# A fused attention and mixture-of-experts kernel: first loads split by head, early expert slots reordered, nine register reads moved

## The chip, the cores and the metric

The kernel runs on one core of a Trainium2 chip. Its time is that of the device in microseconds (us), and lower is better. The core has five engines with instruction streams of their own: TensorE (PE, with PEld for its weight loads), VectorE (DVE), ScalarE (ACT), GpSimd (POOL) and SyncE (SP), which mostly issues DMAs. A `q` behind an engine's name (PEldq, SPq) is its sequencer, which issues instructions, reads registers and waits on semaphores.

## The reference, cut to what matters

Three stages feed one another. All is in float32.

```python
scores = scale * q @ k.T                       # 4 batches x 8 heads, 576 x 576, head size 64
attn   = softmax(where(block_i >= block_j, scores, -1e9)) @ v
x      = attn as 2304 tokens x 512
h      = x @ w_in                              # 512 -> 1024
ln     = layernorm(h * softmax(h)) * g_ln
x      = ln @ w_out                            # 1024 -> 512
e_idx  = argmax(x @ w_gate)                    # 8 experts
out[mask] = gate * sigmoid(x @ w_output_gate)[e] * (relu(x[mask] @ w1[e]) @ w2[e])
```

## The kernel before, in words

Every float32 product is made of three products of rounded halves: high x high, high x low and low x high. ScalarE or VectorE makes the high half by a cast, and VectorE or GpSimd the low half by a subtraction. Each engine's instruction order is written out by hand, and semaphores tie the orders together.

**Attention** works on 16 pairs of heads. For each pair SP loads keys and queries twice, into partitions 0 to 63 and 64 to 127 (`load_heads`: two transfers of 288 KB each). `high_k` (ScalarE) scales and rounds the keys and `low_k` (VectorE) makes their low half. `high_q` (VectorE) rounds the queries, and the upper 64 partitions are then replaced by the low half, for pair 0 by VectorE and later by GpSimd (`low_q`). The semaphores `k_split` and `q_split` say that this is done. SP waits for `k_split` and then `q_split` of pair 0 before it loads keys and queries of pair 1 into the same raw buffers. Scores of a pair are made in six units, L0, M0, D, C, L1 and M1; L0 and M0 use head 0 alone, L1 and M1 head 1, D and C both. On VectorE `row_max` gives each unit's maxima and `low` the low half of its transposed probabilities; ScalarE has the exponentials.

**The dense stage** follows, and routes each of 18 tiles' rows to a region of its expert in DRAM.

**The expert stage** has 27 slots of 128 rows, of which a table computed on VectorE says what each holds: 18 are always used, and the nine behind them may be skipped (their row is then `DUMP`). For slot s TensorE runs

```python
turn_h(s)            # L1573: 8 transposes of the hidden tile, PSUM ct_ps
slot_up(s + 1)       # L1558: 24 products into sh_ps
turn_x(s + 2)        # L1528: 4 transposes of the gathered rows
slot_down(s)         # L1590: 24 products into sy_ps
```

ScalarE makes `relu`, the high halves (`x_high`, `h_high`), the scaling by the gate (`slot_scale`, which frees `sy_ps` by `y_scaled`) and the high halves of the next expert's weights (`weight_highs`, L1100, four chunks at a time). VectorE makes the low halves (`x_low`, `h_low`, and `w_lows`, L1262). `ht_hi` and `ht_lo`, the halves of the turned hidden tile, exist once. `w_raw` is the buffer of raw weights. The first slots are special. Slots 0 and 1 begin while the table is still being computed, with `first_up` (L1613) and `first_down` (L1627) in their place; the rows of slots 2 and 3 are loaded by DMAs that ScalarE's queue issues once the table has them. `tabled` counts the table's steps, and 37 (`TABLED`) is its end. Slots 4 to 15 are a loop of three turns; slots 16 to 26 are written out behind it.

A sequencer reads a table word with `read` (`value_load`): L817 for a slot number held in a register, L819 and L821 for a fixed one. On TensorE `row_of(s)` reads, for s from 18 on, the row that says if the slot is used, and keeps it in a register. All nine are read between the loop and slot 16.

Of the kernel before, what the change touches and what calls it, by code (L numbers as in the profile page):

```python
# [13 lines left out]
F32 = mybir.dt.float32  # L14
# [8 lines left out]
P = 128  # L23
# [27 lines left out]
def attention(nc, qT, kT, v, w_in, w_out, g_ln, xT, win_hi, win_lo, wout_hi, wout_lo, const, s_ps, ffn):  # L51


    with ExitStack() as ctx:
# [6 lines left out]
        def sem(name):  # L61
            return ctx.enter_context(nc.semaphore("att_" + name))
# [38 lines left out]
        consts = sem("consts")  # L101
        q_high, k_high = sem("q_high"), sem("k_high")
# [49 lines left out]

        block = ctx.enter_context(nc.Block())

        @block.sync
        def _(sp):
# [31 lines left out]
            load_heads(k_raw, kT, 0, k_in)  # L188
            load_heads(q_raw, qT, 0, q_in)
# [105 lines left out]
        def _(act):  # L295
# [27 lines left out]
            def high_k(i, b):  # L323
                act.wait_ge(k_in, 32 * (i + 1))
                nc.scalar.mul(k_hi[:, b], k_raw[:, :].rearrange("p (h s) -> p h s", h=2), HD ** -0.5).then_inc(k_high, 1)
# [33 lines left out]
            high_k(0, 0)  # L359
# [19 lines left out]
        def _(dve):  # L379
# [22 lines left out]
            def high_q(i, b):  # L402
                dve.wait_ge(q_in, 32 * (i + 1))
                v.tensor_copy(q_st[:, b], q_raw[:, :].rearrange("p (h s) -> p h s", h=2)).then_inc(q_high, 1)
# [26 lines left out]
            def pair(p, b):  # L431
# [17 lines left out]
                if back:  # L449
# [4 lines left out]
            high_q(0, 0)  # L454
            dve.wait_ge(q_high, 1)
            v.tensor_tensor(q_st[HD:P, 0], q_raw[HD:P, :].rearrange("p (h s) -> p h s", h=2),
                            q_st[HD:P, 0].bitcast(F32), ALU.subtract).then_inc(q_split, 1)
            low_k(0, 0)
# [14 lines left out]
        def _(pe):  # L473
# [4 lines left out]
            def score_unit(u, p, b):  # L478
                if not has(p):
                    return  # L480
                if u == "L0":
                    pe.wait_ge(q_split, p + 1)
                    pe.wait_ge(k_split, p + 1)
# [142 lines left out]
EARLY = 2  # L626
# [35 lines left out]
def solu_and_experts(nc, w_gate, w1, w2, w_raw, routed, out, xT, win_hi, win_lo, wout_hi, wout_lo, table, const, exp_w,  # L662
# [8 lines left out]
    with ExitStack() as ctx:  # L671
# [334 lines left out]
        def _(act):  # L1006
# [117 lines left out]
            relu(1)  # L1124
            slot_scale(0, 0, first=True)
            h_high(1)
# [10 lines left out]
            slot_scale(1, 1, first=True)  # L1137
            weight_highs(1, W1_CHUNKS)
            relu(2)
            x_high(3, 1)  # L1140
            weight_highs(1, W2_CHUNKS)
            weight_highs(2, W1_CHUNKS)
            for s in range(EARLY, UNROLL):
                slot(s, s)
# [7 lines left out]
        def _(dve):  # L1152
# [259 lines left out]
            x_low(2, 2)  # L1412
            w_lows(1, W1_CHUNKS)
            x_low(3, 3)
            w_lows(1, W2_CHUNKS)
            w_lows(2, W1_CHUNKS)
            for s in range(EARLY, UNROLL):
                slot(s, s)
# [7 lines left out]
        def _(pe):  # L1426
# [151 lines left out]
            def slot_down(s):  # L1578
                row = row_of(s)

                def products():
                    e, par = read(pe, 0, s, E - 1, row is None), read(pe, 1, s, 1, row is None)
                    if not (type(s) is int and s == 0):
                        pe.wait_ge(y_scaled, s)
                    pe.wait_ge(ht_lo_ready, s + 1)
                    pe.wait_ge(low, CHUNKS * e + CHUNKS)
                    for k in range(FC):
                        c, n = k // 2, k % 2
                        for a, (hs, ws) in enumerate(((ht_hi, w2_hi), (ht_hi, w2_lo), (ht_lo, w2_hi))):
                            done = t.matmul(sy_ps[:, :], hs[:, k * P:(k + 1) * P],  # L1590
                                            ws[:, bass.ds(par, 1), c, n * D:(n + 1) * D],
                                            start=(k == 0 and a == 0), stop=(k == FC - 1 and a == 2))
                    done.then_inc(sy_ready, 1)

                if_used(row, products, sy_ready, y_scaled, s)
# [55 lines left out]
            first_down(0, range(0, FC))  # L1651
            turn_h(1)
            first_down(1, range(0, 4))
            pe.wait_ge(tabled, TABLED)
            turn_x(2, 2)
            first_down(1, range(4, FC))
            slot_up(2, 0)
            turn_x(3, 3)
# [5 lines left out]
            for s in range(TILES, SLOTS):  # L1664
                row_of(s)
# [73 lines left out]
```

## Time and profile before

| | |
|---|---|
| time of 3 runs, median (lowest to highest) | 798.43 us (797.18 to 799.51) |
| time of the profiled execution | 799.39 us |
| its span, first to last instruction | 797.3 us |
| mean granted TensorE clock | 0.979 of full speed |
| busy: VectorE, ScalarE, GpSimd | 59%, 49%, 30% of the span |

The span is what the profile's times count from; the execution's own time is 2.1 us longer. A busy share is a mean over stages with different limits, so it is the chain of work and the idle times at the changed places that have to be read. The granted clock has two levels here, 0.50 (1.2 GHz) and 1.00 (2.4 GHz); a stretch with both shows a value between them.

### The profile page before, as it was taken

The numbers are of one execution on the slowest core, as the hardware profiler recorded it, in microseconds if no ns is written. First come the engines' busy times: TensorE is split into PE (matmuls) and PEld (weight loads), VectorE is DVE, ScalarE is ACT, GpSimd is POOL, SyncE is SP. The second block draws the span as 40 slices with busy tenths as digits, with TensorE's granted clock in tenths as the row PEclk, the third lists the DMA queues.
The fourth block names the chain that finished last, engine by engine and source line by source line (L and its number), as shares of the span: only waits on it lengthen the run. The fifth ranks groups of instructions, "written<-read, shape, count | busy, mean of one in ns | idle before, by whom it ended". The sixth has DMA issues, their size and how long they took to land.

```text
span 797.3 us, 15311 instructions
## 1 busy us (share of the span) xinstructions
PE 731.8 (92%) x4211; PEld 617.3 (77%) x4212; DVE 469.5 (59%) x1148; ACT 388.5 (49%) x830; POOL 241.9 (30%) x249
## 2 busy tenths in 40 slices
PE   3899999999998999999999999889999899989971
PEld 3788888888886888888888877668888788878851
DVE  3778878787865675757575764653411471515124
ACT  2678788887872224332323243254422562616236
POOL 1666657575654222442222211000100100000002
PEclk9999999999999999999999999999999999999985
DMA  6363645546302330211000001863710393615310
GB/s 161 95 167 96 152 115 131 136 117 150 89 18 103 126 133 14 79 47 45 13 27 13 27 14 54 311 239 129 264 54 26 92 328 114 213 65 199 100 41 5
DMA packets 36711, 85.77 MB, mean 108 GB/s; under 512 B 5232, under 2 KB 9328, under 8 KB 36656
## 3 DMA queue, kind: packets, MB, share of 16 engines
q1 hardware_dynamic: 32112, 73.81, 31.0%
q0 software_dynamic: 3680, 9.75, 3.2%
q10 hardware_dynamic: 864, 1.59, 0.5%
q8 instruction: 22, 0.36, 0.2%
q14 instruction: 33, 0.27, 0.1%
HBM read 69.04 MB, written 18.44 MB: 110 GB/s over the span
## 4 chain that ended last, share of the span: by engine, by line
PE 60%; DVE 3%; ACT 3%; issue 2%; ACTq 0%; POOL 0%; DVEq 0%; POOLq 0%
PE score_ps L1558 13%; PE score_ps L1590 13%; PE ffn_y_ps L1470 13%; PE score_ps L1435 10%; PE ffn_ct_ps L1459 2%; PE ffn_ct_ps L1573 2%; PE ffn_g_ps L1485 2%; PE score_ps L1613 1%; PE score_ps L1627 1%; PE score_ps L1528 1%; PE ffn_g_ps L1479 1%; ACT moe_ht_hi L1084 1%; ACT moe_hid L1080 1%; ACT w_hi L1100 1%; DVE w_raw L1175 0%
## 5 line engine op out<-in xcount | busy, mean ns | idle before, releaser
L994 POOL DMA_INDIRECT out<-moe_y,moe_token x27 | 30.1, 1113 | 261.5 <-ACT moe_y L1090 261.0
L1252 DVE TENSOR_TENSOR moe_ht_lo<-ffn_ct_ps,moe_ht_hi 128x1024 fp32r<-128x1024 f32 x27 | 33.0, 1223 | 86.0 <-ACT moe_ht_hi L1084 86.0
L392 DVE TENSOR_REDUCE att_neg_max<-score_ps 128x1 f32<-128x512 f32 (+3 forms) x112 | 57.9, 541 | 37.7 <-PE score_ps L497 21.5
L311 ACT CAST att_pt_hi<-att_t_ps 128x512 fp32r<-128x512 f32 (+2 forms) x128 | 58.0, 479 | 44.3 <-PE att_t_ps L521 39.2
L399 DVE TENSOR_TENSOR att_pt_lo<-att_t_ps,att_pt_hi 128x512 fp32r<-128x512 f32 (+2 forms) x128 | 66.5, 540 | 1.8 <-ACT att_pt_hi L311 1.4
L1558 PE MATMUL score_ps<-w_hi,moe_x_hi 128*128 x152 | 62.3, 410 | 4.1 <-DVE w_lo L1262 2.1
L1262 DVE TENSOR_TENSOR w_lo<-w_raw,w_hi 128x1024 f32 x48 | 55.6, 1220 | 17.3 <-ACT w_hi L1100 16.2
L1590 PE MATMUL score_ps<-w_hi,moe_ht_hi 128*128 x152 | 62.2, 409 | 2.4 <-DVE moe_ht_lo L1252 2.2
L502 PE MATMUL score_ps<-att_k_hi,att_q_st 128*128 128x512 f32 (+3 forms) x128 | 51.3, 402 | 12.9 <-DVE att_k_lo L408 12.2
L958 POOL DMA_INDIRECT routed<-ffn_row,ffn_place_u x18 | 18.8, 1044 | 139.8 <-DVE ffn_place_u L1239 123.3
L1080 ACT ACTIVATE moe_hid<-score_ps 128x1024 f32<-128x1024 f32 x27 | 27.8, 1030 | 68.1 <-PE score_ps L1558 61.8
L1590 PE MATMUL score_ps<-w_lo,moe_ht_hi 128*128 x152 | 60.7, 399 | 0.0
L1590 PE MATMUL score_ps<-w_hi,moe_ht_lo 128*128 x152 | 60.6, 398 | 0.0
L1558 PE MATMUL score_ps<-w_lo,moe_x_hi 128*128 x152 | 60.5, 398 | 0.0
L1558 PE MATMUL score_ps<-w_hi,moe_x_lo 128*128 x152 | 60.5, 398 | 0.0
L1470 PE MATMUL ffn_y_ps<-w_hi 128*128 128x512 f32 x144 | 59.9, 416 | 0.0
L1470 PE MATMUL ffn_y_ps<-w_lo,w_hi 128*128 128x512 f32 x144 | 56.9, 395 | 0.0
L1470 PE MATMUL ffn_y_ps<-w_hi,w_lo 128*128 128x512 f32 x144 | 56.9, 395 | 0.0
L1090 ACT ACTIVATE moe_y<-score_ps,moe_factor 128x512 f32<-128x512 f32 x27 | 18.6, 690 | 72.9 <-PE score_ps L1590 66.2
L530 PE MATMUL att_o_hi<-att_pt_hi,att_v_hi 128*64 128x320 f32 (+2 forms) x160 | 48.3, 302 | 5.7 <-DVE att_pt_lo L399 5.0
L1100 ACT CAST w_hi<-w_raw 128x1024 f32 x48 | 46.8, 1047 | 11.6 <-issue 11.6
L1435 PE MATMUL score_ps<-w_hi 128*128 128x512 f32 x128 | 49.9, 390 | 0.5 <-POOL w_lo L903 0.5
(274 smaller groups left out, 2040.5 us busy)
## 6 DMA issues: line engine op xcount, KB each, us to landing
w_raw<-in_w SPq DMA_DIRECT2D x64, 512.0 KB, 5.2
att_k_raw<-in_kT SPq DMA_DIRECT2D x32, 288.0 KB, 4.4
att_q_raw<-in_qT SPq DMA_DIRECT2D x32, 288.0 KB, 4.3
moe_x_row<-routed SPq DMA_DIRECT2D x25, 258.0 KB, 2.9
routed<-ffn_padding SPq DMA_DIRECT2D x20, 258.0 KB, 4.1
att_v_raw<-in_v SPq DMA_DIRECT2D x32, 160.0 KB, 3.2
att_w_raw<-in_w_in SPq DMA_DIRECT2D x8, 256.0 KB, 4.4
att_w_raw<-in_w_out SPq DMA_DIRECT2D x8, 256.0 KB, 4.2
```

The source lines that it names most:

```text
L311: done = nc.scalar.copy(dst(pt_hi), src)
L392: done = v.tensor_reduce(neg_max[:, b, c:c + 1], score[u][:, c0:c0 + min(P * (i + 1), SEQ)], AX_X, ALU.max, negate=True)
L399: done = v.tensor_tensor(dst(pt_lo), src, dst(pt_hi).bitcast(F32), ALU.subtract)
L502: t.matmul(score[u][:, c0:c0 + w], lhs, k_hi[:, b, h, 0:w], start=True, stop=False)
L530: done = t.matmul(out[0:HD, q0 - base:q1 - base], vs[0:k, h, j, :], ps[0:k, h, j * PT_STEP + q0:j * PT_STEP + q1], start=(first and a == 0 ...
L1080: nc.scalar.activation(hid[:, :], sh_ps[:, :], ACT.Relu).then_inc(relu_ready, 1)
L1100: nc.scalar.copy(hi[:, bass.ds(1 - par, 1), k, :], w_raw[:, c, :]).then_inc(high, 1)
L1262: v.tensor_tensor(lo[:, bass.ds(1 - par, 1), k, :], w_raw[:, c, :], hi[:, bass.ds(1 - par, 1), k, :].bitcast(F32), ALU.subtract).then_inc( ...
L1435: done = t.matmul(h_ps[:, b, n * 512:(n + 1) * 512], xs[:, b, k, :], ws[:, 2 * k + n, :], start=(k == 0 and a == 0), stop=(k == DC - 1 and ...
L1470: done = t.matmul(y_ps[:, :], cs[:, b, k * P:(k + 1) * P], ws[:, k, :], start=(k == 0 and a == 0), stop=(k == FC - 1 and a == 2))
L1558: done = t.matmul(sh_ps[:, n * 512:(n + 1) * 512], xs[:, b, k * P:(k + 1) * P], ws[:, bass.ds(par, 1), k, n * 512:(n + 1) * 512], start=(k ...
L1590: done = t.matmul(sy_ps[:, :], hs[:, k * P:(k + 1) * P], ws[:, bass.ds(par, 1), c, n * D:(n + 1) * D], start=(k == 0 and a == 0), stop=(k ...
```

## The change

It has three parts.

- **The first pair.** The keys and queries of pair 0 come head by head, in eight transfers of half the size; the queries of head 0 are issued by ScalarE's queue ahead of everything else on it, the rest by SP. ScalarE and VectorE split head 0 first and head 1 behind it. TensorE waits for head 0 alone before L0 and M0, and for head 1 before D. VectorE splits head 1 before its first row maximum. Since pair 0 has semaphores of its own, `high_k` and `high_q` of later pairs wait for 32 less.
- **The early slots.** TensorE turns the hidden tile of slot 1 in the middle of the down product of slot 0, and the rows of slot 3 ahead of the up product of slot 2. ScalarE waits for the down product of slot 0 and makes `h_high(1)` before `slot_scale(0)`. It makes `x_high(3)` before the first weights, and `h_high(2)` between the two halves of an expert's weights. VectorE makes `x_low(3)` before the first weights and `h_low(2)` between the halves. What `slot(2, 2)` did on these two engines is written out in the new order.
- **The nine reads.** They stand in the down products of slots 16 and 17, one behind each group of three products until all nine are made: eight in slot 16 and one in slot 17.

```diff
+        def load_head(eng, raw, src, h, done):
+            for r in (0, HD):
+                eng.dma_start(raw[r:r + HD, h * SEQ:(h + 1) * SEQ], src[0, :, h * SEQ:(h + 1) * SEQ]).then_inc(done, 16)
 # SP
-            load_heads(k_raw, kT, 0, k_in)
-            load_heads(q_raw, qT, 0, q_in)
+            load_head(sp, k_raw, kT, 0, k_first[0])
+            load_head(sp, k_raw, kT, 1, k_first[1])
+            load_head(sp, q_raw, qT, 1, q_first[1])
 # ScalarE
-            high_k(0, 0)
+            load_head(act, q_raw, qT, 0, q_first[0])
+            for h, high_done in ((0, k_head_high), (1, k_high)):
+                act.wait_ge(k_first[h], 32)
+                nc.scalar.mul(k_hi[:, 0, h, :], k_raw[:, h * SEQ:(h + 1) * SEQ], HD ** -0.5).then_inc(high_done, 1)
 # VectorE
-            high_q(0, 0)
-            dve.wait_ge(q_high, 1)
-            v.tensor_tensor(q_st[HD:P, 0], ...).then_inc(q_split, 1)
-            low_k(0, 0)
+            def split_head(h, k_done, k_low, q_done, q_low):
+                at = slice(h * SEQ, (h + 1) * SEQ)
+                dve.wait_ge(k_done, 1)
+                v.scalar_tensor_tensor(out=k_lo[:, 0, h, :], in0=k_raw[:, at], ...).then_inc(k_low, 1)
+                dve.wait_ge(q_first[h], 32)
+                v.tensor_copy(q_st[:, 0, h, :], q_raw[:, at]).then_inc(q_done, 1)
+                dve.wait_ge(q_done, 1)
+                v.tensor_tensor(q_st[HD:P, 0, h, :], q_raw[HD:P, at], ..., ALU.subtract).then_inc(q_low, 1)
+            split_head(0, k_head_high, head_split, q_head_high, head_split)
+            split_head(1, k_high, k_split, q_high, q_split)
             row_max("L0", 0, 0)
 # TensorE
-                if u == "L0":
+                if u == "L0" and is_first(p):
+                    pe.wait_ge(head_split, 2)
+                elif u == ("D" if is_first(p) else "L0"):
                     pe.wait_ge(q_split, p + 1)
                     pe.wait_ge(k_split, p + 1)
 # ScalarE, early slots
             relu(1)
+            act.wait_ge(sy_ready, 1)
+            h_high(1)
             slot_scale(0, 0, first=True)
-            h_high(1)
...
             x_high(2, 0)
             slot_scale(1, 1, first=True)
+            x_high(3, 1)
             weight_highs(1, W1_CHUNKS)
             relu(2)
-            x_high(3, 1)
+            h_high(2)
             weight_highs(1, W2_CHUNKS)
             weight_highs(2, W1_CHUNKS)
-            for s in range(EARLY, UNROLL):
-                slot(s, s)
+            weight_highs(2, W2_CHUNKS)
+            relu(3)
+            x_high(4, 0)
+            weight_highs(3, W1_CHUNKS)
+            slot_scale(2, 2)
+            slot(3, 3)
 # VectorE, early slots
             x_low(2, 2)
+            x_low(3, 3)
             w_lows(1, W1_CHUNKS)
-            x_low(3, 3)
+            h_low(2)
             w_lows(1, W2_CHUNKS)
             w_lows(2, W1_CHUNKS)
-            for s in range(EARLY, UNROLL):
-                slot(s, s)
+            w_lows(2, W2_CHUNKS)
+            x_low(4, 0)
+            w_lows(3, W1_CHUNKS)
+            slot(3, 3)
 # TensorE, slot_down's products, behind the three products of k
+                        if type(s) is int and TILES - 2 <= s < TILES:
+                            later = TILES + (s - TILES + 2) * FC + k
+                            if later < SLOTS:
+                                row_of(later)
 # TensorE, early slots and loop
-            first_down(0, range(0, FC))
+            first_down(0, range(0, 4))
+            pe.wait_ge(ht_lo_ready, 1)
             turn_h(1)
+            first_down(0, range(4, FC))
             first_down(1, range(0, 4))
             pe.wait_ge(tabled, TABLED)
             turn_x(2, 2)
             first_down(1, range(4, FC))
+            turn_x(3, 3)
             slot_up(2, 0)
-            turn_x(3, 3)
             for s in range(EARLY, UNROLL):
                 slot(s, s)
             with pe.Fori(1, whole) as i:
                 for k in range(UNROLL):
                     slot(UNROLL * i + k, k)
-            for s in range(TILES, SLOTS):
-                row_of(s)
             for s in range(UNROLL * whole, SLOTS):
```

## Rows read from the trace of the kernel before

**Rows 1.** The page: busy time, share of the span, instructions.
```profile
PE 731.8 (92%) x4211; PEld 617.3 (77%) x4212; DVE 469.5 (59%) x1148; ACT 388.5 (49%) x830; POOL 241.9 (30%) x249
```

**Rows 2.** Chain that ended last, behind the slot loop: start us, us, what.
```profile
708.77 1.70 issue
710.47 1.09 PE ffn_ct_ps L1573 x8
711.56 0.46 issue
712.02 7.35 PE score_ps L1558 x24
...
725.38 0.87 PE ffn_ct_ps L1573 x8
726.25 5.58 PE score_ps L1558 x24
```

**Rows 3.** TensorE's sequencer: the nine reads, then the loop's: count, ns, first and last start.
```profile
L821 PEldq TENSOR_LOAD <-table x9: 294/301/315, 704.7 to 709.8; - x9
...
L817 PEldq TENSOR_LOAD <-table x20: 295/302/552, 644.0 to 700.2; - x20
```

**Rows 4.** Stretches: width, busy PE, PEld, DVE, ACT, POOL, granted clock, DMA share, GB/s.
```profile
712.02:715.50 3.48, 3.48 (x9) 2.76 (x10) 1.22 (x1) 0.59 (x1) 0.00 (x0) 0.52 0.16 62
...
512.20:514.65 2.45, 0.02 (x2) 0.01 (x1) 1.28 (x2) 1.01 (x1) 1.00 (x1) 1.00 1.04 401
```

**Rows 5.** Timeline of the first 22 us: start us, us, instruction [idle before <-releaser].
```profile
5.89 1.16 ACT L325 ACTIVATE att_k_hi<-att_k_raw 128x1152 fp32r<-128x1152 f32 x1 [3.84 <-DMA att_k_raw<-in_kT]
8.50 0.76 DVE L404 CAST att_q_st<-att_q_raw 128x1152 fp32r<-128x1152 f32 x1 [8.38 <-DMA att_q_raw<-in_qT]
9.30 1.36 DVE L456 TENSOR_TENSOR att_q_st<-att_q_raw,att_q_st 64x1152 fp32r<-64x1152 f32 x1
10.68 1.36 DVE L408 SCALAR_TENSOR_TENSOR att_k_lo<-att_k_raw,att_k_hi 128x1152 fp32r<-128x1152 f32 x1
...
12.19 0.77 PE L502 MATMUL score_ps<-att_k_hi,att_q_st 128*128 128x512 f32 x1 [12.19 <-DVE att_k_lo L408]
...
19.60 0.76 DVE L404 CAST att_q_st<-att_q_raw 128x1152 fp32r<-128x1152 f32 x1 [1.53 <-DMA att_q_raw<-in_qT]
...
21.70 0.63 PE L521 MATMUL att_t_ps<-ident,att_prob_D 128*128 128x128 f32 x4 [1.47 <-DVE att_pt_lo L399]
```

**Rows 6.** Timeline of SP's queue up to 14 us.
```profile
13.22 1.23 SPq L159 DMA_DIRECT2D att_q_raw<-in_qT  x2
```

**Rows 7.** DMA rate over the first 10 us, in 40 equal parts.
```profile
GB/s 0 0 0 0 0 0 0 0 184 92 111 276 406 313 221 258 276 221 184 240 258 258 240 184 240 240 258 163 171 226 215 266 365 393 359 377 385 385 303 73
```

**Rows 8.** Timelines of ScalarE, VectorE and TensorE in the early slots.
```profile
512.25 1.01 ACT L1084 CAST moe_ht_hi<-ffn_ct_ps 128x1024 fp32r<-128x1024 f32 x1 [0.18 <-PE ffn_ct_ps L1573]
...
522.57 0.69 ACT L1090 ACTIVATE moe_y<-score_ps,moe_factor 128x512 f32<-128x512 f32 x1 [2.14 <-PE score_ps L1627]
524.53 3.90 ACT L1100 CAST w_hi<-w_raw 128x1024 f32 x4 [1.27 <-issue]
...
526.35 4.63 DVE L1262 TENSOR_TENSOR w_lo<-w_raw,w_hi 128x1024 f32 x4 [5.00 <-ACT w_hi L1100]
...
514.65 0.50 PE L1627 MATMUL score_ps<-w_hi,moe_ht_hi 128*128 128x512 f32 x1 [2.43 <-DVE moe_ht_lo L1252]
...
529.40 1.09 PE L1573 MATMUL ffn_ct_ps<-ident,moe_hid 128*128 128x128 f32 x8 [0.84 <-ACT moe_hid L1080]
531.95 0.49 PE L1558 MATMUL score_ps<-w_hi,moe_x_hi 128*128 x1 [1.46 <-DVE moe_x_lo L1248]
```

**Rows 9.** Chain that ended last, in the early slots: start us, us, what.
```profile
517.72 1.41 issue
...
538.24 0.15 issue
538.39 5.84 PE score_ps L1590 x24
```

More of the change, by code:

```diff
@@ L101, in attention @@
         consts = sem("consts")
+        q_first, k_first = ([sem(f"{n}_first_{h}") for h in (0, 1)] for n in "qk")
+        k_head_high, q_head_high, head_split = sem("k_head_high"), sem("q_head_high"), sem("head_split")
         q_high, k_high = sem("q_high"), sem("k_high")
@@ L323, in high_k @@
             def high_k(i, b):
-                act.wait_ge(k_in, 32 * (i + 1))
+                act.wait_ge(k_in, 32 * i)
                 nc.scalar.mul(k_hi[:, b], k_raw[:, :].rearrange("p (h s) -> p h s", h=2), HD ** -0.5).then_inc(k_high, 1)
@@ L402, in high_q @@
             def high_q(i, b):
-                dve.wait_ge(q_in, 32 * (i + 1))
+                dve.wait_ge(q_in, 32 * i)
                 v.tensor_copy(q_st[:, b], q_raw[:, :].rearrange("p (h s) -> p h s", h=2)).then_inc(q_high, 1)
@@ L452, in pair @@
                 low("L1", p, b)
-            high_q(0, 0)
-            dve.wait_ge(q_high, 1)
-            v.tensor_tensor(q_st[HD:P, 0], q_raw[HD:P, :].rearrange("p (h s) -> p h s", h=2),
-                            q_st[HD:P, 0].bitcast(F32), ALU.subtract).then_inc(q_split, 1)
-            low_k(0, 0)
+            def split_head(h, k_done, k_low, q_done, q_low):
+                at = slice(h * SEQ, (h + 1) * SEQ)
+                dve.wait_ge(k_done, 1)
+                v.scalar_tensor_tensor(out=k_lo[:, 0, h, :], in0=k_raw[:, at], scalar=HD ** -0.5,
+                                       in1=k_hi[:, 0, h, :].bitcast(F32), op0=ALU.mult, op1=ALU.subtract).then_inc(k_low, 1)
+                dve.wait_ge(q_first[h], 32)
+                v.tensor_copy(q_st[:, 0, h, :], q_raw[:, at]).then_inc(q_done, 1)
+                dve.wait_ge(q_done, 1)
+                v.tensor_tensor(q_st[HD:P, 0, h, :], q_raw[HD:P, at], q_st[HD:P, 0, h, :].bitcast(F32),
+                                ALU.subtract).then_inc(q_low, 1)
+            split_head(0, k_head_high, head_split, q_head_high, head_split)
+            split_head(1, k_high, k_split, q_high, q_split)
             row_max("L0", 0, 0)
```

## The prediction

> **What bounds the kernel now.** I read the page first: TensorE is busy for nine tenths of the span [rows 1], so time can only be won where it stands idle or runs at its lower clock. Then I followed the chain of work that ended last. Through the expert slots it is TensorE nearly without a break; turning the hidden tile and the next up product take 0.87 + 5.58 us when nothing is in the way [rows 2]. The change touches the only three places where this chain, or what stands ahead of it, is broken for another reason than the arithmetic: the first 20 us of attention [rows 5 to 7], the early slots from 512 to 538 us [rows 8, 9], and the end of the slot loop at 708.8 us [rows 2]. The rest of the program waits on semaphores only, so I take it that a stretch that ends earlier moves all that follows by as much.
>
> **Part A, the nine reads.** Before, TensorE's sequencer reads nine words of the table one after the other when the loop has ended. The reads begin at 704.7 us and the ninth begins at 709.8 [rows 3]: (709.8 - 704.7) / 8 = 0.64 us each, 5.8 us in all. They begin 4.07 us before the last product ends (708.77), because the sequencer runs that far ahead of the array; the rest shows as an idle time of 1.70 us [rows 2]. Three more losses follow from the queue having run dry. The eight transposes take 1.09 instead of 0.87 us. The two reads ahead of the next up product, which the lead hides elsewhere, show as 0.46 us. And the up product takes 7.35 instead of 5.58 us [rows 2], because the granted clock falls to 0.52, the lower level of 1.2 GHz, for 3.5 us [rows 4]. Sum: 1.70 + 0.22 + 0.46 + 1.77 = **4.15 us**.
>
> After, the reads stand behind groups of three products in the down products of slots 16 and 17, eight and one. A group lasts 5.58 / 8 = 0.70 us on the array and a read holds the sequencer for 0.64, so the lead of 4 us hardly shrinks, and the loop's own reads, twenty of them in 56 us, sit between products without a gap [rows 3]. The cover is thin in rate (0.06 us a group) but deep in stock (4 us). Were it gone, each read would show in full, 5.8 us. The transposes of slot 16 then follow the loop as in any other slot. What else could be late: ht_lo of slot 16, ready 0.87 + 1.0 + 1.2 us behind the start of the transposes ([rows 8, 4] have the two casts) and hidden by 5.58 us of products. I take the full 4.15; the lower bound is 1.70 + 0.22 + 0.46 = 2.4, if the low clock comes anyway. The queue rule of the Trainium skill speaks against this part: TensorE: Matmul & The Clock Gate, Architectural detail, gives TensorE's queue 64 entries. A weight load and a product are two entries, so that is 32 products or 7.4 us of lead as an estimate, which would hide all nine reads already, and this part would then be worth nothing. The trace disagrees: a lead of 4.07 us is some 17 products.
>
> **Part B, the first pair.** Before: keys land at 5.89, queries at 8.50; VectorE copies the queries (0.76), subtracts for their low half (1.36) and for the keys' (1.36), and the first product starts at 12.19 [rows 5]. But the first product isn't what binds next. SP waits for these splits before it loads pair 1, whose queries are issued at 13.22 [rows 6] and land at 19.60; VectorE waits 1.53 us for them with its row maxima and low halves queued behind, and TensorE's next transposes wait for these [rows 5]. So part B is worth what that issue moves, not what the first product moves.
>
> After, by halves of these durations. Each first transfer is half as big, and keys and queries of head 0 go down two queues. Summing the rate row (40 bins of 0.25 us), the first 590 KB had moved by 4.5 us and all 1,180 KB by 7.1 us [rows 7], and the waits ended 1.4 us behind each. Head 0 of both is 590 KB again, so its keys land between 4.8 (alone) and 5.9 (shared with all); I take 5.5. ScalarE's high half 0.6: 6.2. VectorE's three operations 0.7 + 0.4 + 0.7 and gaps: 8.2, and the first product starts there, 4.0 us earlier. The total of bytes being the same, the last queries land near 8.5 still. Head 1: keys' low half to 8.95 (SP then issues pair 1's keys, 0.6 us each [rows 6]), the queries' two operations to 10.1, and the query loads go out at 10.15 instead of 13.22: **3.1 us**. VectorE's first row maximum is queued behind head 1's split and starts at 10.15, some 0.7 us later than its product allows, which takes no more from the 4.0 than pair 1's loads do anyway. The two DMA issues on ScalarE stand ahead of its table load and cost nothing: ScalarE waited 3.84 us for the keys [rows 5]. Best case, with keys at 4.8 to 5.0: 3.7. Worst, if smaller pieces delay the last queries to 10: 2.0. [...]
>
> **Part C, the early slots.** Turning slot 1 inside the first down product wins nothing by itself: ScalarE's ht_hi of slot 1 overwrites what that product reads, must now wait for its end, and so starts where it did, at 512.25, and the wait of 2.43 us behind it stays [rows 8]. That is its cost and its gain: nothing. slot_scale of slot 0 goes behind it, 0.7 us under VectorE's 1.2. The rows of slots 2 and 3 are issued by ScalarE's queue as before or, held behind that scale, up to 0.7 later; the wait of 1.41 us for them stays [rows 9].
>
> What changes is behind 522 us. Before, TensorE waits 0.84 us for relu of slot 2, which stands behind four weight copies on ScalarE, and then 1.46 us for x_lo of slot 3, which stands behind four weight subtractions on VectorE [rows 8]. After, x_lo of slot 3 is done ahead of the weights. Its transposes now precede the up product of slot 2 (same sum), but x_high of slot 3 must await them, at 523.0 instead of the scale's 522.57, and holds the weight copies and the relu by 0.43 us: turn_h of slot 2 starts at 529.83. Then come the two table reads on an empty queue, as in part A, where the up product began 1.55 us behind the transposes (710.47 to 712.02 [rows 2]): 531.4 against 531.95, a gain of 0.55. The next down product no longer waits 0.15 and doesn't restart from an empty queue (5.84 against 5.58) [rows 9]: 0.41 more, less 0.1 for the transposes' reads: **0.9 us**. Bounds: 1.4 if the copies aren't held, 0.2 if the rows come 0.7 late. The second expert's weights, which this order postpones on neither engine by more than some us, aren't wanted in these slots.
>
> **Sum.** 4.15 + 3.1 + 0.9 = 8.15 us. The profiled execution took 799.39 (span 797.3), so 791.2; its time lies 0.96 above the median of the runs, 798.43, against which the forecast is **790.3 us**.
>
> **Rivals.**
> - *The low clock stays or comes elsewhere.* An idle time of 2.45 us at 512.2 kept the full clock while 1.7 and 0.46 at 708.8 lost it [rows 4, 2], so idle time alone doesn't tell me. All stretches behind 20 us move by 3 us against whatever decides it. One stretch costs 1.8 us: 792.1.
> - *The first pair's pieces are slow.* Pieces of 2,304 instead of 4,608 bytes, two queues at once. If all four transfers of keys and queries took twice the 5.1 us, the queries would land at 13.6, the pair 1 loads would go out at 14.9, and part B would cost 1.7 instead of winning 3.1: 795.1. A mild form (last queries at 10) gives 791.4.
> - *The idle time at the loop's end isn't the reads'.* It could be the code behind the loop being fetched. Then part A gives nothing: 794.4. Against it: nine reads at an even 0.64 us fill exactly that time.
> - *Slower: the reads between products starve the array.* If the sequencer needed more than 0.70 us for a read and three products and had no stock, each group would wait for its read: 9 x 0.64 = 5.8 us idle, and products at the low clock (+0.2 us each, 48 of them) another 9.6. Against the 4.15 won: 798.43 - 4.0 + 15.4 - 4.15 = 805.7. It decides from a sequencer time of 0.70 + 4.07 / 8 = 1.2 us a group on, where eight of them use up the stock. The loop's reads speak against it.
>
> **How the numbers follow.** Chances: forecast 0.60 (788.5 to 791.8), low clock 0.13, slow pieces 0.12 (a third of it near 795), idle not the reads' 0.07, two of these together, near 797 and so no change, 0.05, starved array 0.03. Best bounds together 3.7 + 1.4 + 4.15 = 9.25 give 789.2, and a low-clock stretch fewer elsewhere 787.4; worst bounds 2.4 + 2.0 + 0.2 = 4.6 give 793.8. The range is 787.3 to 795.0. About 0.3% (2.4 us) is what a measurement tells from no change. Faster 0.92, same 0.05, slower 0.03.
>
> **What would show it.** The loop's end: no idle time between the down product of slot 15 and the transposes of slot 16, products of slot 17 at 5.58 us, and L821's reads spread over the down product of slot 16. The start: first product near 8.2, pair 1's query loads issued near 10.2 and landed near 16.5. The early slots: x_lo of slot 3 before the weights, no 1.46 us wait, still 2.4 and 1.4 us of idle before and inside the second down product. It is wrong if query loads go out after 12, if reads open gaps inside slot 16, or if new low-clock stretches appear.

## The result and the profile after

The changed kernel takes 791.58 us, the median of 7 runs (789.45 to 793.93); the kernel before took 799.19 beside it (7 runs, 797.18 to 803.05). The ratio is 0.9909, with a 95% interval of 0.9888 to 0.9930. So it is faster by 7.6 us, where 8.15 were forecast, and 1.3 us above the time of 790.3; 0.8 of the 1.3 lie in the kernel before, which took 799.19 here and 798.43 when the forecast was made.

The profiled execution is its fastest, 789.45 us with a span of 787.4, which is 9.9 less than before's span. Its busy times, beside [rows 1]:
```profile
PE 727.9 (92%) x4211; PEld 614.3 (78%) x4212; DVE 470.2 (60%) x1151; ACT 389.0 (49%) x831; POOL 242.2 (31%) x249
```
TensorE is busy for 3.9 us less with the same 4,211 products: that is clock, not work. To see where the 9.9 us went I compare the same points of both executions (before, after, how much earlier; from the timelines, and from slot 15's down product to slot 18's up product from the chains that ended last):

| instruction | before | after | earlier |
|---|---|---|---|
| first product of attention | 12.19 | 8.05 | 4.14 |
| pair 1's query loads issued | 13.22 | 9.88 | 3.34 |
| transposes of unit D | 21.70 | 18.39 | 3.31 |
| first down product of slot 1 | 514.65 | 509.76 | 4.89 |
| transposes of slot 3's hidden tile | 544.06 | 538.68 | 5.38 |
| down product of slot 15 | 703.17 | 697.75 | 5.42 |
| end of slot 17's up product | 719.37 | 709.81 | 9.56 |
| up product of slot 18 | 726.25 | 717.29 | 8.96 |
| transposes of slot 18 | 737.68 | 729.00 | 8.68 |

The first pair gives 3.31, the early slots 5.38 - 4.89 = 0.49, the loop's end 9.56 - 5.42 = 4.14, of which 0.88 are given back at slot 18. Two steps belong to no edit: 1.6 us between 21.70 and 514.65, and 1.56 in the last down product (7.42 us before, 5.86 after). Both are low clock. Before has two stretches of it between these points, from 26 and from 483 us, and this execution one, from 252; and before has one in the last down product, where this execution has none. They are taken up below.

**The start.** The timeline of the first 19 us after, beside [rows 5, 6]:
```profile
5.27 0.68 ACT L370 ACTIVATE att_k_hi<-att_k_raw 128x576 fp32r<-128x576 f32 x1 [1.69 <-DMA att_k_raw<-in_kT]
5.98 0.76 DVE L468 SCALAR_TENSOR_TENSOR att_k_lo<-att_k_raw,att_k_hi 128x576 fp32r<-128x576 f32 x1 [5.86 <-ACT att_k_hi L370]
6.66 0.45 DVE L471 CAST att_q_st<-att_q_raw 128x576 fp32r<-128x576 f32 x1
7.15 0.76 DVE L473 TENSOR_TENSOR att_q_st<-att_q_raw,att_q_st 64x576 fp32r<-64x576 f32 x1
...
8.05 0.77 PE L523 MATMUL score_ps<-att_k_hi,att_q_st 128*128 128x512 f32 x1 [8.05 <-DVE att_q_st L473]
8.61 0.45 DVE L471 CAST att_q_st<-att_q_raw 128x576 fp32r<-128x576 f32 x1
9.10 0.76 DVE L473 TENSOR_TENSOR att_q_st<-att_q_raw,att_q_st 64x576 fp32r<-64x576 f32 x1
...
9.88 11.03 SPq L166 DMA_DIRECT2D att_q_raw<-in_qT  x4
9.88 0.69 DVE L403 TENSOR_REDUCE att_neg_max<-score_ps 128x1 f32<-128x512 f32 x1
...
16.29 0.76 DVE L415 CAST att_q_st<-att_q_raw 128x1152 fp32r<-128x1152 f32 x1 [2.36 <-DMA att_q_raw<-in_qT]
...
18.39 0.63 PE L542 MATMUL att_t_ps<-ident,att_prob_D 128*128 128x128 f32 x4 [1.51 <-DVE att_pt_lo L410]
```
VectorE is busy without a gap from 5.98 on, so the last queries had landed by 8.61. The query loads go out the moment VectorE's last half-size subtraction ends, and TensorE's wait at unit D is still 1.5 us: 4.14 us won at the first product became 3.31 there, because pair 1's loads moved by 3.34.

**The early slots.** Timelines of ScalarE, VectorE and TensorE, beside [rows 8]:
```profile
509.76 0.50 PE L1661 MATMUL score_ps<-w_hi,moe_ht_hi 128*128 128x512 f32 x1 [2.43 <-DVE moe_ht_lo L1279]
514.23 0.63 PE L1558 MATMUL score_ps<-ident,moe_x_row 128*128 128x128 f32 x4 [1.42 <-issue]
...
518.51 0.50 PE L1588 MATMUL score_ps<-w_hi,moe_x_hi 128*128 x1 [0.42 <-issue]
...
519.02 0.68 DVE L1275 TENSOR_TENSOR moe_x_lo<-score_ps,moe_x_hi 128x512 fp32r<-128x512 f32 x1
520.10 3.90 ACT L1121 CAST w_hi<-w_raw 128x1024 f32 x4 [1.24 <-issue]
522.24 4.63 DVE L1289 TENSOR_TENSOR w_lo<-w_raw,w_hi 128x1024 f32 x4 [2.54 <-ACT w_hi L1121]
524.38 1.02 ACT L1101 ACTIVATE moe_hid<-score_ps 128x1024 f32<-128x1024 f32 x1 [0.39 <-PE score_ps L1588]
525.46 1.09 PE L1603 MATMUL ffn_ct_ps<-ident,moe_hid 128*128 128x128 f32 x8 [1.11 <-ACT moe_hid L1101]
526.99 0.49 PE L1588 MATMUL score_ps<-w_hi,moe_x_hi 128*128 x1 [0.43 <-DVE w_lo L1289]
```
The waits of 2.43 and 1.42 us stay, x_lo of slot 3 is done before the weights, and the 1.46 us wait for it is gone. But relu of slot 2 no longer stands behind the weight copies (they end at 524.00); it waits 0.39 us for the up product itself, which has started behind an idle 0.42 that wasn't there before.

**The loop's end.** The chain that ended last and the timeline of TensorE, beside [rows 2]:
```profile
697.75 5.60 PE score_ps L1620 x24
703.35 0.87 PE ffn_ct_ps L1603 x8
704.22 5.59 PE score_ps L1588 x24
```
```profile
715.66 1.04 PE L1603 MATMUL ffn_ct_ps<-ident,moe_hid 128*128 128x128 f32 x8
717.29 0.50 PE L1588 MATMUL score_ps<-w_hi,moe_x_hi 128*128 x1 [0.59 <-DVE w_lo L1289]
```
Slot 15's down product, slot 16's transposes and slot 17's up product follow each other without idle time or low clock, as forecast. Then comes a new idle time of 0.59 us before slot 18's up product, which then takes 5.84 us instead of 5.58. The sequencer's reads, beside [rows 3]: the eight row reads between slot 16's products, then slot 18's expert and buffer.
```profile
L842 PEldq TENSOR_LOAD <-table x8: 299/301/308, 708.4 to 714.9; - x8
```
```profile
L840 PEldq TENSOR_LOAD <-table x2: 296/300/303, 715.7 to 716.4; - x2
```
The row reads begin at 708.44, 709.33 and so on to 714.89: (714.89 - 708.44) / 7 = 0.92 us apart, where a group of three products lasts 0.70 on the array. The sequencer loses 0.22 us a group. How far ahead it is can be read off: slot 17's up product ends at 709.81 and the row transposes take 0.44, so the first group leaves the array at 710.95, 2.5 us after the read behind it began; the eighth leaves at 709.81 + 0.44 + 5.58 = 715.83, 0.94 after its read began. The transposes add 0.87 to this stock, so the array is free at 716.70, but the eighth read and slot 18's two need the sequencer until 717.1.

### The profile page after: what moved, and what is told of

It reads as the page before. It is cut to its first block, busy times and chain, and to the rows that moved or that the text cites. A ratio compares the mean times of both kernels' runs of the same rounds, so it can differ in the third digit from the quotient of the medians.

```text
span 787.4 us, 15346 instructions
## 1 busy us (share of the span) xinstructions
PE 727.9 (92%) x4211; PEld 614.3 (78%) x4212; DVE 470.2 (60%) x1151; ACT 389.0 (49%) x831; POOL 242.2 (31%) x249
## 4 chain that ended last, share of the span: by engine, by line
PE 60%; ACT 3%; issue 2%; DVE 2%; POOL 1%; ACTq 1%; DVEq 0%; POOLq 0%
PE score_ps L1588 13%; PE ffn_y_ps L1500 13%; PE score_ps L1620 12%; PE score_ps L1465 11%; PE ffn_g_ps L1515 2%; PE ffn_ct_ps L1489 2%; PE ffn_ct_ps L1603 2%; PE score_ps L1647 1%; PE score_ps L1661 1%; PE score_ps L1558 1%; PE ffn_g_ps L1509 1%; ACT moe_hid L1101 1%; DVE w_lo L1289 1%; ACT moe_ht_hi L1105 1%; ACT w_hi L1121 1%
```

## The experiments

Each kernel ran beside the kernel before on the same chip. Its median was 799.85 (25 runs) beside experiments 1 to 4, 800.58 (one run) beside 5 to 8, and 799.89 (11 runs) beside 9 to 11. Experiments 4 to 8 are one execution each, so they are read by their traces and not by their times.

**1 to 3: each part alone.** The nine reads alone (the first diff), the first pair alone, the early slots' order alone, each with the change's own lines and nothing else of it.
```diff
+                        if type(s) is int and TILES - 2 <= s < TILES:
+                            later = TILES + (s - TILES + 2) * FC + k
+                            if later < SLOTS:
+                                row_of(later)
...
-            for s in range(TILES, SLOTS):
-                row_of(s)
```


> The kernel before with the nine reads alone moved (part A). My theory, from the two traces: up product of slot 17 gains the full 4.15 us, and 0.85 of it is given back at the up product of slot 18, because the reads in the down product of slot 16 come 0.92 us apart where a group of three products lasts 0.70, and use up the sequencer's lead. So the transposes of slot 18 come 3.3 us earlier against those of slot 8 than before, and the median is 3.3 lower (795.9 against 799.2), give or take a low-clock stretch of 1.6 to 1.8. Rival, that the idle time at the loop's end was the fetch of the code behind it: the 1.7 us stay and only 0 to 1 us is won.

> The kernel before with the first pair alone changed (part B). My theory: pair 1's query loads go out at 9.9 us and land at 16.3, 3.3 us earlier than before, and everything up to the first stretch at the low clock is 3.3 earlier; median 3.3 lower (795.9), with 1.6 to 1.8 more or less where a low-clock stretch goes or comes. Rival, that the whole 4.9 us by which the changed kernel is ahead at the first expert slot belong to this part and not to the clock: 4.9 in every run.

> The kernel before with the early slots alone reordered (part C). My theory: transposes of slot 3 come 0.5 us earlier than before, 0.9 less 0.4 that show as idle time ahead of the up product of slot 2; the median differs by no more than the noise of the runs. Rival, that the part is worth its forecast 0.9 and the rest was lost to the shift of the other parts: 0.9 here, with no idle time ahead of the up product of slot 2.

Measured:

| kernel | median us (runs) | ratio, 95% interval | in its trace |
|---|---|---|---|
| reads alone | 796.91 (10) | 0.9964, 0.9942 to 0.9985 | slot 9 to slot 18 transposes 115.48 us, before 118.80: 3.32 won |
| first pair alone | 796.92 (10) | 0.9961, 0.9935 to 0.9987 | first expert up product 3.06 earlier, with one low-clock stretch more ahead of it |
| early slots alone | 797.05 (10) | 0.9963, 0.9943 to 0.9982 | transposes of slot 3 0.76 earlier, counted from the first expert product |

The idle time of 0.59 us at slot 18 is in the first as well, so it belongs to the reads. (The expectations call slot 9 here slot 8.) The rival that all 4.9 us ahead at the first expert slot were the first pair's is out: alone it is 3.0 to 3.1 ahead there. The three gains, 2.9, 2.9 and 2.8 us, each known to 1.6 to 2.1 either way, add up to 8.7, near the 7.6 to 8.6 measured for all together. But the third was expected to be within the noise, and is 2 us more than its trace accounts for (end of this part).

**4: weights at a fixed address.** Why 0.92 us a group, when a read takes 0.64? One theory: the group's array instructions cost the sequencer the other 0.28 us because the address of the expert's weights comes from a register. The rival: slot 18 waits for w_lo, as the releaser in the timeline says. Here the down product of slot 16 takes its weights from buffer 0 always, which may be another expert's.
```diff
-                                            ws[:, bass.ds(par, 1), c, n * D:(n + 1) * D],
+                                            (ws[:, 0:1, c, n * D:(n + 1) * D] if type(s) is int and s == TILES - 2
+                                             else ws[:, bass.ds(par, 1), c, n * D:(n + 1) * D]),
```


> The changed kernel, but the down product of slot 16 takes its weights at a fixed place (the first of the two buffers) and not at one from a register, so its result may be another expert's. Theory one: a read costs the sequencer 0.64 us and the six array instructions with an address from a register the other 0.28, so with fixed addresses the reads in slot 16 come about 0.70 us apart, paced by the array, the lead stays near 4 us and the 0.59 us of idle time ahead of the up product of slot 18 is gone. Theory two: the 0.28 us is what going from array instructions to a read and back costs, whatever the addresses: reads stay 0.92 apart and the 0.59 us stays.

One execution took 789.25 us. The eight reads begin at 709.1 to 713.9, 0.69 us apart, and the idle time is gone:
```profile
716.53 1.03 PE L1603 MATMUL ffn_ct_ps<-ident,moe_hid 128*128 128x128 f32 x8
717.32 0.48 PE L1588 MATMUL score_ps<-w_hi,moe_x_hi 128*128 x1
```
What the edit takes out can be seen among the sequencer's instructions at the products' line. In the changed kernel, from 708.0 to 715.6 us, there are two for each of slot 16's groups:
```profile
L1620 PEldq FUSED_REGOPS  x8: 46/46/51, 708.2 to 714.7; - x8
L1620 PEldq ALU_OP  x8: 32/32/32, 708.3 to 714.8; - x8
```
With the fixed address there is none of either from 708.9 to 714.7. So the 0.28 us is not six array instructions at 0.05 each: only the three products of a group take the weights at a register's address (the three weight loads take the hidden tile at a fixed one), and ahead of them the sequencer works out the address with these two register instructions. In slot 15's down product, which has no reads, they come 0.24 us apart from group to group (695.69, 695.93, 696.17, 696.40).

VectorE's weight subtractions of that slot in this kernel, then in the changed one:
```profile
714.63 4.63 DVE L1289 TENSOR_TENSOR w_lo<-w_raw,w_hi 128x1024 f32 x4 [1.57 <-ACT w_hi L1121]
```
```profile
713.76 4.63 DVE L1289 TENSOR_TENSOR w_lo<-w_raw,w_hi 128x1024 f32 x4 [1.58 <-ACT w_hi L1121]
```
They run 0.87 us later than in the changed kernel, and slot 18's product starts only 0.03 later (717.32 against 717.29), with nothing idle before it. So w_lo isn't what it waited for in the changed kernel: there the sequencer was late, and the releaser named was merely the last semaphore event.

**5 and 6: where else the reads can stand.** Each row read at its first use (the four lines of the change taken out and none put in), or one behind every second group:
```diff
-                        if type(s) is int and TILES - 2 <= s < TILES:
-                            later = TILES + (s - TILES + 2) * FC + k
-                            if later < SLOTS:
-                                row_of(later)
+                        if type(s) is int and TILES - 2 <= s < TILES and k % 2:
+                            row_of(TILES + (s - TILES + 2) * FC // 2 + k // 2)
```


> The changed kernel without the nine reads ahead: each slot's row is read where the slot first needs it, ahead of its up product. If the lead of the sequencer is what covers a read (shown by the fixed addresses), one more read a slot, 0.64 us, fits into 4 us of lead: no idle time ahead of the up product of slot 18 (0.59 before), transposes of slot 18 come 0.88 us earlier behind those of slot 8 (115.50 us in the changed kernel, so 114.6). Rival: the branch on the row, not the reads ahead, is what shows there; then the 0.59 us stays.

> The changed kernel with a read behind every second group of three products in slots 16 and 17 (eight reads, the ninth at its use). A group with a read took the sequencer 0.92 us and one without costs it 0.28 by the same theory: 1.2 us for two groups, which last 1.39 us on the array. So the lead is kept, and the transposes of slot 18 come 0.88 us earlier, as with the reads at use. Rival, that any read between products costs the lead for good: some of the 0.59 us of idle time remains.

At use: 791.45 us, no idle time before slot 18, and 116.15 us from slot 9 to slot 18's transposes, in which a low-clock stretch at 631 to 635 makes slot 10's turn 1.53 longer than in the changed kernel (16.40 against 14.87); without it 114.62, against 115.50 in the changed kernel. Spread: 788.23 us, and 114.61 over the same stretch, so 0.89 won. Its chain runs through slot 18 without idle time:
```profile
708.56 5.57 PE score_ps L1620 x24
714.13 0.87 PE ffn_ct_ps L1603 x8
715.01 5.58 PE score_ps L1588 x24
```
Both say the same: the sequencer's lead covers any one read, and runs out only where eight stand behind consecutive groups.

**7: the early slots' reads ahead.** If the missing 0.4 us of part C are the two reads before slot 2's up product, reading expert and buffer of slots 2 and 3 ahead of slot 3's transposes must bring them back, and the wait named w_lo before slot 3's up product goes too.
```diff
...
+            known = {s: (read(pe, 0, s, E - 1), read(pe, 1, s, 1)) for s in (2, 3)}
             turn_x(3, 3)
-            slot_up(2, 0)
-            for s in range(EARLY, UNROLL):
-                slot(s, s)
+            slot_up(2, 0, known[2])
+            slot(2, 2, known=known[3])
+            slot(3, 3)
```


> The changed kernel with the expert and buffer of slots 2 and 3 read into registers before the transposes of slot 3's rows, while TensorE is still in the down product of slot 1. Theory one: the 0.42 us ahead of the up product of slot 2 and the 0.43 ahead of that of slot 3 are the two reads on an empty queue: both vanish (below 0.1), slot 2's product and all behind it come 0.4 earlier and slot 3's 0.8 in all. Theory two: the second wait is for the weights' low halves, which the profile names (they end 0.10 us before it): then the up product of slot 3 starts 0.1 us behind them still; they come with ScalarE's copies, which start behind x_high of slot 3 and so do not move, and only the first 0.4 is won on the way and lost again there.

789.78 us. Slot 2's up product begins at 517.98 straight behind the transposes of slot 3 (517.63), slot 3's at 525.94 straight behind the transposes of slot 2:
```profile
517.63 0.60 PE L1558 MATMUL score_ps<-ident,moe_x_row 128*128 128x128 f32 x4
...
525.09 1.09 PE L1603 MATMUL ffn_ct_ps<-ident,moe_hid 128*128 128x128 f32 x8 [1.28 <-ACT moe_hid L1101]
```
```profile
522.38 4.63 DVE L1289 TENSOR_TENSOR w_lo<-w_raw,w_hi 128x1024 f32 x4 [2.54 <-ACT w_hi L1121]
```
w_lo is 0.14 us later than in the changed kernel, yet slot 3's product starts 1.05 earlier (525.94 against 526.99). From slot 2's row transposes to slot 3's hidden ones it is 23.41 us against 24.45: 1.04 won, by moving four reads.

**8: what binds the start.** Theory: pair 1's query load, which waits for head 1's split. Rival: the first row maximum, queued behind head 1's split. Here the maximum stands ahead of it.
```diff
             split_head(0, k_head_high, head_split, q_head_high, head_split)
-            split_head(1, k_high, k_split, q_high, q_split)
             row_max("L0", 0, 0)
+            split_head(1, k_high, k_split, q_high, q_split)
```


> The changed kernel with VectorE's first row maximum ahead of the split of head 1. Theory one, that pair 1's query loads bind the start: the split of head 1 ends 2.0 us later (about 11.9 against 9.9 for the query loads), pair 1's queries land near 18.3 against 16.3, and everything up to the first expert slot is 2.0 us later. Rival, that the first products and maxima bind: 0 to 0.7 us earlier, since the first maximum comes at 9.4 and not at 9.9.

792.67 us. SP's issue and VectorE's copy of pair 1's queries:
```profile
11.95 10.40 SPq L166 DMA_DIRECT2D att_q_raw<-in_qT  x3
...
18.37 0.76 DVE L415 CAST att_q_st<-att_q_raw 128x1152 fp32r<-128x1152 f32 x1 [3.05 <-DMA att_q_raw<-in_qT]
```
The issue is 2.07 us later than 9.88, the copy 2.08 later than 16.29, unit D's transposes 2.08 later (20.47), and the first expert down product is 2.03 later (502.74 against 500.71). The load binds. That the 2.08 arrives at the experts as 2.03 is in part luck, because the two executions have their low-clock stretches at different places on the way (two by 29 us here, one at 252 there): against the six other executions with the changed kernel's start the down product is 1.5 to 3.9 later.

**9 to 11: versions that go on from this.** The changed kernel again; with 6 and 7 together; and with pair 1's keys and queries also loaded by head, each as soon as that head of the first pair is split.
```diff
+            sp.wait_ge(head_split, 1)
+            load_head(sp, k_raw, kT, 0, k_in, 1)
+            sp.wait_ge(head_split, 2)
+            load_head(sp, q_raw, qT, 0, q_in, 1)
             sp.wait_ge(k_split, 1)
-            load_heads(k_raw, kT, 1, k_in)
+            load_head(sp, k_raw, kT, 1, k_in, 1)
             sp.wait_ge(q_split, 1)
-            load_heads(q_raw, qT, 1, q_in)
+            load_head(sp, q_raw, qT, 1, q_in, 1)
...
-                act.wait_ge(k_in, 32 * i)
+                act.wait_ge(k_in, 32 * (i + 1))
```


> The changed kernel once more, as the measure for the next two on the same chip: 791.5 to 792.5, 0.991 of the kernel before. If the number of stretches at the low clock is what spreads the runs, their times and mean granted clocks lie on a line again, 1.7 us to 0.002 of clock.

> The changed kernel with the expert and buffer of slots 2 and 3 read ahead and the row reads behind every second group. From the single looks: 1.04 us in the early slots and 0.88 at slot 18, so 1.9 us under the changed kernel, near 790. Rival: with the idle times gone the time only moves into the waits of the end or into stretches at the low clock; then under 1 us.

> The same, and pair 1's keys and queries loaded head by head too, head 0's as soon as head 0 of pair 0 is split. If pair 1's query loads bind the start, they land 1.0 to 1.5 us earlier (15.0 to 15.3 against 16.3; SP has eight issues of 0.6 us from 7.1 on), all behind is as much earlier, and the median is 2.9 to 3.4 us under the changed kernel. Rival: the eight transfers share the DMA engines with the values and weights still arriving until 9.5 us and land no earlier, so no gain over the kernel without this.

| kernel | median us (6 runs each) | ratio, 95% interval |
|---|---|---|
| changed again | 791.29 (788.46 to 792.02) | 0.9891, 0.9855 to 0.9926 |
| both read edits | 789.65 (787.78 to 792.17) | 0.9880, 0.9842 to 0.9917 |
| and pair 1 by head | 787.69 (786.61 to 792.22) | 0.9865, 0.9826 to 0.9903 |

The second is 1.6 us under the changed kernel, where 1.9 were expected. The last has the lowest median, 3.6 under it, where 2.9 to 3.4 were expected; its runs overlap with the changed kernel's, so how much of the 3.6 is real the runs don't settle. Its trace shows the steps: queries issued in halves, the second half 0.94 us later than the whole before (10.82 against 9.88), and yet all landed 1.12 us sooner (15.17 against 16.29), unit D at 17.28 against 18.39. At 230 us, up to where neither this execution nor the changed kernel's has a low-clock stretch, the lead over the changed kernel is still 1.1. The expectation for the changed kernel's own runs missed: on a line of 1.7 us to 0.002 of clock, its runs at 0.976 and 0.985 would differ by 7.7 us, and they took 791.39 and 788.46.
```profile
8.27 1.23 SPq L158 DMA_DIRECT2D att_q_raw<-in_qT  x2
...
10.82 1.23 SPq L158 DMA_DIRECT2D att_q_raw<-in_qT  x2
...
15.17 0.76 DVE L419 CAST att_q_st<-att_q_raw 128x1152 fp32r<-128x1152 f32 x1 [1.44 <-DMA att_q_raw<-in_qT]
...
17.28 0.63 PE L546 MATMUL att_t_ps<-ident,att_prob_D 128*128 128x128 f32 x4 [1.52 <-DVE att_pt_lo L414]
```

**The low clock.** In every trace TensorE's granted clock falls to half in a few places for 3.4 us each, sometimes two in a row, and for some 20 us at the end. A stretch takes 1.7 us of products. Two such stretches, in the changed kernel and in its second profile (columns as in [rows 4]):
```profile
252.50:255.90 3.40, 3.40 (x10) 2.64 (x10) 3.01 (x5) 1.29 (x3) 0.00 (x0) 0.56 0.99 329
```
```profile
509.50:512.90 3.40, 2.70 (x6) 2.15 (x7) 2.17 (x10) 0.00 (x0) 1.00 (x1) 0.54 1.05 404
```
In its profile the kernel before has four (from 26, 483, 712 and 767 us), the reads alone four (two between 22 and 30, 483, 763), the changed kernel one (252), and the same kernel in its second profile five (two between 18 and 26, 479, 510, 759). So most of them differ in number and place from one execution of the same program to the next. One doesn't. At the loop's end all three traces with the nine reads at their old place have a stretch (from 709.0 with the first pair alone, 710.6 with the early slots alone, 712.0 before), and none of the ten with the reads moved has one. The reads alone, then the first pair alone, at that place:
```profile
709.80:713.20 3.40, 3.40 (x16) 2.78 (x16) 1.23 (x1) 1.01 (x1) 0.98 (x1) 1.00 0.20 80
```
```profile
708.95:712.35 3.40, 3.02 (x7) 2.44 (x8) 1.23 (x1) 0.97 (x1) 0.00 (x0) 0.51 0.19 77
```
What a stretch costs depends on where it falls. Followed instruction by instruction against other executions of the same code, it is 1.77 us at the loop's end, 1.5 to 1.6 at 483 and 631, 1.0 at 252 and 0.9 at 26; and the reads alone, with two near 26, are no later there than before with one. The runs agree: over 91 runs, compared within their nine groups, 0.002 of mean clock goes with 0.9 us. (The six further runs of the changed kernel beside its first profile had mean clocks of 0.979 to 0.983 and took 791.33 to 793.93 us, where the profiled one had 0.985 and took 789.45.) Brought to the same mean clock by this slope, the reads alone give 2.5 us, the first pair 3.1 and the early slots 1.5, each give or take 0.8: 7.1 together. The two groups of runs of the changed kernel give 6.3 (against the 25 runs of before, as those beside it have no clock on record) and 7.5. The mean clock itself was 0.9778 before and 0.9783 for the reads alone, 0.9777 for the first pair, 0.9800 for the early slots and 0.9806 for the changed kernel. Why it is higher with the early slots' order is open.

**The early slots once more.** The 0.49 us of the first table compares two executions. Counted from the first down product of slot 1 to the transposes of slot 3, the three traces with the old order take 29.42, 29.79 and 29.71 us, and the seven with the new order and its reads in place 28.64 to 29.13, 28.81 on average: 0.83 less. This has two parts. From slot 2's row transposes on it is 24.94 to 25.00 in the old order and 24.34 to 24.63 in the new: 0.5 won on average. The rest is that slot 2's rows landed sooner, 4.39 to 4.70 us behind that down product in the old order and 4.13 to 4.41 in the new. They are loaded from 1.5 us ahead of it in both. In the old order GpSimd's store of slot 0's output went out 0.2 us ahead of that load, and in the new one, with the scaling behind `h_high(1)`, 1.6 us behind it. That the two transfers got in each other's way is the likely reason; no run tests it. Beside this 0.8, the 1.5 of the runs at the same mean clock is within their noise.

## Why the prediction came out as it did

**Part B was right**, in size and in mechanism: 3.31 us against 3.1, first product at 8.05 against 8.2, query loads out at 9.88 against 10.15, landed by 16.29 against 16.5. That the loads bind and not the first product is shown by experiments 8 and 11, from both sides. The rival of slow pieces is out, with the last queries down by 8.61. The eight head loads overlapped, as the four did in [rows 7].

**Part A had the right cause and missed a term.** The 4.15 us forecast for the idle times, the transposes and the low clock came at their place, 4.14. Code fetched behind the loop, the rival cause of the idle time, is out: moving the reads alone took all 1.70 us away. The step that failed is "the lead of 4 us hardly shrinks": it compared 0.64 us for a read with 0.70 for a group and took the group's own instructions to cost the sequencer nothing. They cost 0.28, nearly all of it the two register instructions for the weights' address: 0.92 a group. The lead was mis-sized too: 4 us is what it had grown to at the end of a down product without reads, and behind the first group of one it is 2.5, after the slot's own reads. Seven further groups take 7 x 0.22 = 1.6 us of it, and the loop's two reads for slot 18 then fall short: 0.59 us idle and 0.26 for the restart. Net 3.3. The rival "reads between products starve the array" named this mechanism and placed its point of decision at 1.2 us a group in a whole slot; the real loss came below that point, because the slot starts with less than 4.07 us of lead and the loop's own reads draw on the same stock right after. Experiment 4 shows the 0.28 (there the eighth group leaves the array 2.8 us after its read begins, 716.7 against 713.9), and 5 and 6 show that the same reads cost nothing when they are spread.

A fixed address keeps a lead of 2.8 us, and before, the lead was 4.07, 17 products. The Trainium skill's 64 queue entries (TensorE: Matmul & The Clock Gate, Architectural detail), as an estimate 7.4 us, would have hidden the nine reads before and the shortfall of eight groups after; neither trace agrees.

**Part C came near its size, 0.8 against 0.9, by a miss and a gain that nobody forecast.** Where the 0.9 was worked out, behind slot 2's rows, it was 0.5. The waits that were to stay stayed (2.43 and 1.42 us), ht_hi of slot 1 brought nothing, and slot 3's up product stands 1.53 us behind the transposes, as taken from the loop's end (1.55). The term that was mis-sized is the "0.1" for the reads behind slot 3's transposes. They come on an empty queue before slot 2's up product and show as 0.42 us. The weight copies held relu by 0.45, as forecast (0.43), and then relu waited 0.39 more for that up product, so slot 2's transposes start 0.95 us later against what precedes them. The prediction had the price of two reads on an empty queue from the loop's end (0.46 us) and applied it at one of the two places where it held. Experiment 7 shows it. The other 0.3, on average, is slot 2's rows landing sooner, where the prediction had them the same or later; that the sum comes out near 0.9 is luck.

**The low clock** rival is out where it said "stays": the stretch at the loop's end went in all ten traces with the reads moved. That one comes elsewhere instead is open: without it the mean clock should be 0.002 higher, and for the reads alone it was 0.0005 higher, known to about 0.001. The medians moved by 7.6 with a mean clock that rose by 0.003. Part A counted on 0.002 of that; by the runs of the single parts it came with the early slots' order, which no step foresaw.

## What to carry to other kernels

Count a sequencer's work in the same way as an engine's: reads and the register instructions behind a computed address, against the time the array needs for the same group, and then the stock over the whole stretch up to the next place where it refills, not up to the end of the moved lines. Behind any wait the stock is empty, and each read there costs its full price, so put reads ahead of the wait. A stretch of low clock is no fixed price: compare several traces before one of them is charged to an edit. And when a timeline names a releaser that ended just before (here 0.02 and 0.12 us), move that releaser (here by 0.14 and by 0.87 us) before you believe it.

## What the runs showed of the hardware

- A group of three products whose operand stands at a register's address has two register instructions on TensorE's sequencer. They came 0.24 us apart from group to group, and a read of 0.64 beside them made it 0.92 a group; without them it was 0.69.
- Four reads of table words ahead of their use instead of on an empty queue were worth 1.04 us.
- The same program showed one low-clock stretch of 3.4 us in one execution and five in another, at different places. One cost between 0.9 and 1.8 us, and over 91 runs 0.002 of mean clock went with 0.9 us.
- An idle time of 1.7 us and one of 0.46 behind it at the loop's end went with a low-clock stretch in three traces of three; without them none of ten traces had one there.
